# Attention with a three-bank ring in PSUM, and hashes in the banks of the row maxima

**Profiler page.** One profiled execution on the slowest core, in us unless ns is written; L12 is line 12 of the kernel. 1 busy time (PEld: TensorE's weight loads), 2 busy tenths in 40 slices (PEclk: granted clock), 3 DMA queues, 4 the chain that ended last, 5 costly groups with the idle time before them and its releaser, 6 DMA issues.

```text
span 632.4 us, 9795 instructions
## 1 busy us (share of the span) xinstructions
PE 579.3 (92%) x2896; PEld 436.5 (69%) x2897; DVE 393.0 (62%) x626; ACT 290.9 (46%) x446; POOL 229.4 (36%) x164
## 2 busy tenths in 40 slices
PE   2779999999999999999999999877999999999983
PEld 0556565566556556788888888766888888888862
DVE  2747788887788845645555667774646565664420
ACT  1245645456555453433443625633546445455310
POOL 4267879788797785100001302110010010001010
PEclk9998999999999999999999999979999999999997
DMA  6698485957768930699200102556664665572100
GB/s 185 161 244 223 118 226 141 244 160 227 192 159 233 311 118 1 213 371 356 96 0 1 67 18 92 201 193 230 201 224 164 206 247 189 184 232 100 33 6 33
DMA packets 49146, 104.32 MB, mean 165 GB/s; under 512 B 7501, under 2 KB 10445, under 8 KB 49104
## 3 DMA queue, kind: packets, MB, share of 16 engines
q1 hardware_dynamic: 41536, 91.57, 46.9%
q10 hardware_dynamic: 5328, 5.91, 3.7%
q0 software_dynamic: 2240, 6.31, 2.6%
HBM read 52.15 MB, written 32.62 MB: 134 GB/s over the span
## 4 chain that ended last, share of the span: by engine, by line
PE 79%; DVE 8%; ACT 3%; issue 3%; DMA 2%; SPq 2%; ACTq 1%; POOL 0%; DVEq 0%; POOLq 0%
PE PS L539 9%; PE PS L725 5%; PE PS L727 5%; PE PS L726 5%; PE PS L666 5%; PE PS L527 5%; PE PS L668 5%; PE PS L667 5%; PE PS L507 4%; PE PS L528 4%; PE PS L612 3%; DVE at_rec L836 3%; PE PS L570 3%; PE PS L572 3%; PE PS L614 3%; PE PS L613 3%
## 5 line engine op out<-in xcount | busy, mean ns | idle before, releaser
L1245 ACT ACTIVATE at_PT<-PS 128x384 f32<-128x384 f32 x192 | 84.7, 489 | 87.0 <-PE PS L528 86.3
L1511 POOL TENSOR_TENSOR at_acc<-at_acc,at_PT 128x768 f32<-128x768 f32 x64 | 108.1, 1689 | 11.1 <-ACT at_PT L1245 5.2
L815 DVE TENSOR_REDUCE sb_nm<-PS 128x1 f32<-128x768 f32 x96 | 89.6, 949 | 25.7 <-PE PS L507 22.8
L1175 DVE TENSOR_TENSOR at_W<-at_raw,at_W 128x2048 f32 (+1 forms) x28 | 63.0, 2288 | 42.5 <-ACT at_W L1334 42.2
L1570 POOL DMA_INDIRECT out<-at_yb,sb_to x16 | 15.8, 986 | 188.8 <-DVE at_yb L1187 188.8
L527 PE MATMUL PS<-at_A,at_B 102*128 102x384 f32 x192 | 75.2, 392 | 4.6 <-ACT at_PT L1245 4.6
L539 PE MATMUL PS<-at_PT,at_V 128*64 128x385 f32 x384 | 68.5, 489 | 6.1 <-DVE at_xT L847 4.8
L1334 ACT ACTIVATE at_W<-at_raw 128x2048 f32 (+1 forms) x32 | 59.8, 1907 | 23.1 <-issue 23.1
L528 PE MATMUL PS<-at_A,at_B 128*128 128x384 f32 x192 | 67.3, 351 | 0.0
L507 PE MATMUL PS<-at_B,at_A 76*128 76x384 f32 x192 | 58.0, 391 | 6.8 <-DMA at_B<-at_HB 4.8
L836 DVE RECIPROCAL at_rec<-at_rec 128x128 f32<-128x128 f32 x48 | 42.9, 926 | 34.1 <-ACT at_rec L1251 34.1
(11 more groups left out here) (168 smaller groups left out, 1092.0 us busy)
## 6 DMA issues: line engine op xcount, KB each, us to landing
at_raw<-w SPq DMA_DIRECT2D x32, 1024.0 KB, 6.0
rows_by_expert<-at_blank SPq DMA_DIRECT2D x5, 2570.0 KB, 24.0
rows_by_expert<-at_empty SPq DMA_DIRECT2D x4, 1542.0 KB, 7.4
at_A<-at_H SPq DMA_DIRECT2D x32, 192.0 KB, 2.7
rows_by_expert<-at_empty SPq DMA_DIRECT2D x11, 514.0 KB, 4.7
at_B<-at_H SPq DMA_DIRECT2D x28, 192.0 KB, 3.7
at_stg<-w_solu SPq DMA_DIRECT2D x16, 256.0 KB, 4.3
at_XS<-rows_by_expert ACTq DMA_DIRECT2D x16, 256.0 KB, 2.6
```

Of the source, the lines that this page charges most:

```text
L815: dve.tensor_reduce(nm[:, col:col + 1], slot(h, j), AX.XY, ALU.max, negate=True).then_inc(s_nm, 1)
L1245: fn(PT[:, kt, g, 0:HALF], PS[:, STB + g, 0:HALF], ACT.Exp, scale=SCALE).then_inc(s_exp, 1)
L1511: pool.tensor_tensor(total, PT[:, 0, :, 0:HALF] if kt == 1 else total, PT[:, kt, :, 0:HALF], ALU.add).then_inc(s_acc, 1)
```

**Timings so far.**

| what | value |
|---|---|
| time, median of 3 runs | 636.93 us (635.82 to 637.64) |
| profiled execution | 634.21 us, span 632.4 us |
| PE busy | 579.3 us (92%) |
| DVE busy | 393.0 us (62%) |
| ACT busy | 290.9 us (46%) |
| POOL busy | 229.4 us (36%) |

**Reference program.**

```python
q_bits = (np.einsum('bhsd,dk->bhsk', q, proj) > 0)     # k_bits likewise; 6 bits -> bucket
mask = q_bucket[:, :, :, None] == k_bucket[:, :, None, :]
scores = np.where(mask, scale * np.matmul(q, k.transpose(0, 1, 3, 2)), -1e9)
attn = np.exp(scores - np.max(scores, axis=-1, keepdims=True))
attn = attn / (np.sum(attn, axis=-1, keepdims=True) + 1e-09)
out = np.matmul(attn, v)                                # 2 x 8 heads, 768 x 768 scores, head size 64
```

**Change tried.** The scores, the sums and the turned maxima now take banks 4, 5 and 7 in turn (`ring`); each use waits for the reader of the use three places before it. ScalarE copies the turned maxima to SBUF (`maxima_out`), and VectorE places them from there. A hash takes one turn of the two pairs of banks that the leading products use; `hash_bits` moves to the front of VectorE's work for a head. GpSimd's `weights_low` comes after all additions of a head, where it came after the first. The waits for the last output transfers move from GpSimd to the end of SyncE's program.

```diff
-        STB, PVB, RB = 4, 6, 7
+        PVB, RB, RING_BANKS = 6, 7, (4, 5, 7)
         def slot(h, j):
-            n = (TILES * h + j) % 2
+            n = turn_of(h, j) % 2
             return PS[:, 2 * n:2 * n + 2, 0:HALF]
+        def turn_of(h, j):
+            return TILES * h + j + sum(TILES * (2 * p - 2) + 4 <= TILES * h + j for p in range(2, PAIRS))
+        def ring():
+            uses = [("turned", 0)]
+            for h in range(HEADS):
+                for kt in range(KT):
+                    uses += [("score", h, kt, 0), ("score", h, kt, 1)]
+                    if kt == 2:
+                        uses += [("sums", h - 1)] * (h > 0) + [("turned", h + 1)] * (h + 1 < HEADS)
+            return uses + [("sums", HEADS - 1)]
+        def bank_of(*use):
+            return RING_BANKS[(place_in_ring[use] + 2) % 3]
+        def ring_free(eng, *use):
+            if place_in_ring[use] < 3:
+                return
+            kind, n, *rest = ring_uses[place_in_ring[use] - 3]
+            if kind == "score":
+                eng.wait_ge(s_exp, 2 * (KT * n + rest[0]) + rest[1] + 1)
+            elif kind == "sums":
+                eng.wait_ge(s_sum, n + 1)
+            else:
+                eng.wait_ge(s_mr, n + 1)
+        def free_slot(eng, h, j):
+            i, hash_before = TILES * h + j, {TILES * (2 * p - 2) + 4: p for p in range(2, PAIRS)}
+            if i in hash_before:
+                eng.wait_ge(s_nm, i)
+            elif i - 1 in hash_before:
+                eng.wait_ge(s_bits, hash_before[i - 1] + 1)
+            else:
+                wait(eng, s_nm, i - 1)
+        def hash_bank(p):
+            return 2 * ((TILES * (2 * p - 2) + 4 + p - 2) % 2)
...
+            when = rare_slots(sp)
+            for s in range(SLOTS - RARE - 2, SLOTS):
+                with when(s):
+                    sp.wait_ge(e_out[s % 2], 16 * (s // 2 + 1))
...
             def leading(h, j):
-                wait(pe, s_nm, TILES * h + j - 1)
+                free_slot(pe, h, j)
...
             def turn_maxima(h):
                 pe.wait_ge(s_mm, h + 1)
-                wait(pe, s_sum, h - 1)
+                ring_free(pe, "turned", h)
...
             def products(h, kt):
-                    wait(pe, s_exp, 2 * (KT * h + kt) + g - 1)
-                    mm(PS[:, STB + g, 0:HALF], B1[t][0:ROWS, at_k], A1[t][0:ROWS, at_g], start=True, stop=False)
+                    bank = bank_of("score", h, kt, g)
+                    ring_free(pe, "score", h, kt, g)
+                    mm(PS[:, bank, 0:HALF], B1[t][0:ROWS, at_k], A1[t][0:ROWS, at_g], start=True, stop=False)
...
             def sums(h):
                 pe.wait_ge(s_acc, (KT - 1) * (h + 1))
-                pe.wait_ge(s_bits, min(PAIRS, 2 + h // 2 + 1))
-                pe.wait_ge(s_mc, min(HEADS, h + 2))
+                ring_free(pe, "sums", h)
...
                 if h % 2 == 0 and h // 2 + 2 < PAIRS:
-                    pe.wait_ge(s_mc, h + 2)
-                    hashes(h // 2 + 2, RB)
+                    pe.wait_ge(s_nm, TILES * (h + 2) + 3)
+                    hashes(h // 2 + 2, hash_bank(h // 2 + 2))
...
             def place_maxima(h):
-                dve.wait_ge(s_mt, h + 1)
+                dve.wait_ge(s_mr, h + 1)
                 dve.tensor_tensor(A1[h % SETS][MAXROW:ROWS, :].rearrange("p (j q) -> p j q", j=TILES),
-                                  PS[0:TILES, RB, 0:P].unsqueeze(1).broadcast_to([TILES, TILES, P]),
+                                  mrow[h % 2][0:TILES, :].unsqueeze(1).broadcast_to([TILES, TILES, P]),
...
             for h in range(HEADS):                       # VectorE
+                if h % 2 == 1 and h // 2 + 2 < PAIRS:
+                    hash_bits(h // 2 + 2, hash_bank(h // 2 + 2))
                 if h + 1 < HEADS:
                     maximum(h + 1, TILES - 2)
                     maximum(h + 1, TILES - 1)
                     maxima(h + 1)
-                if h % 2 == 1 and h // 2 + 2 < PAIRS:
-                    hash_bits(h // 2 + 2, RB)
...
+            def maxima_out(h):                           # ScalarE, behind sums_out(h - 2)
+                act.wait_ge(s_mt, h + 1)
+                wait(act, s_mc, h - 1)
+                fn(mrow[h % 2][0:TILES, :], PS[0:TILES, bank_of("turned", h), 0:P], ACT.Copy).then_inc(s_mr, 1)
...
             for h in range(HEADS):                       # GpSimd
                 if h % 2 == 1 and h // 2 + 2 < PAIRS:
                     low_parts(h // 2 + 2)
-                add(h, 1)
+                for kt in range(1, KT):
+                    add(h, kt)
                 weights_low(h)
-                for kt in range(2, KT):
-                    add(h, kt)
...
                     put(s, s % 2)
-                    if s >= SLOTS - RARE - 2:
-                        pool.wait_ge(e_out[s % 2], 16 * (s // 2 + 1))
```

More of the change, by code:

```diff
@@ L232, in build @@
         PT = PT.rearrange("p (k g q) -> p k g q", k=KT, g=2)
+        mrow, w = many("mrow", (w + 7) // 8 * 8, 2, P)
         empty = at("empty", mid - 2 * DM, [P, ROW])
@@ L283, in build @@
         ld_v = [sem(f"ld_v{c}") for c in range(2)]
-        (s_hash, s_bits, s_slot, s_nm, s_mm, s_mt, s_mc, s_st, s_exp, s_acc, s_pv, s_rb, s_sum, s_rec,
+        (s_hash, s_bits, s_slot, s_nm, s_mm, s_mt, s_mc, s_st, s_exp, s_acc, s_pv, s_rb, s_sum, s_mr, s_rec,
          s_fin, s_ones, s_zeros) = [sem(n) for n in ("s_hash", "s_bits", "s_slot", "s_nm", "s_mm", "s_mt", "s_mc",
-                                            "s_st", "s_exp", "s_acc", "s_pv", "s_rb", "s_sum", "s_rec", "s_fin", "s_ones", "s_zeros")]
+                                            "s_st", "s_exp", "s_acc", "s_pv", "s_rb", "s_sum", "s_mr", "s_rec", "s_fin", "s_ones", "s_zeros")]
         m_xh = sem("m_xh")
@@ L320, in slot @@
         def slot(h, j):
-            n = (TILES * h + j) % 2
+            n = turn_of(h, j) % 2
             return PS[:, 2 * n:2 * n + 2, 0:HALF]
+        def turn_of(h, j):
[8 more added lines that the diff above has]
+            return uses + [("sums", HEADS - 1)]
+        place_in_ring = {use: n for n, use in enumerate(ring())}
+        ring_uses = ring()
+        def bank_of(*use):
[20 more added lines that the diff above has]
+            return 2 * ((TILES * (2 * p - 2) + 4 + p - 2) % 2)
         def set_of(h):
@@ L512, in turn_maxima @@
                 pe.wait_ge(s_mm, h + 1)
-                wait(pe, s_sum, h - 1)
-                m = pe.transpose(PS[0:TILES, RB, 0:P], mm_[:, h % 2 * TILES:(h % 2 + 1) * TILES], ident)
+                ring_free(pe, "turned", h)
+                m = pe.transpose(PS[0:TILES, bank_of("turned", h), 0:P], mm_[:, h % 2 * TILES:(h % 2 + 1) * TILES], ident)
                 m.then_inc(s_mt, 1)
@@ L525, in products @@
                     at_g = slice(g * HALF, (g + 1) * HALF)
-                    wait(pe, s_exp, 2 * (KT * h + kt) + g - 1)
-                    mm(PS[:, STB + g, 0:HALF], B1[t][0:ROWS, at_k], A1[t][0:ROWS, at_g], start=True, stop=False)
-                    mm(PS[:, STB + g, 0:HALF], B2[t][:, at_k], A2[t][:, at_g],
+                    bank = bank_of("score", h, kt, g)
+                    ring_free(pe, "score", h, kt, g)
+                    mm(PS[:, bank, 0:HALF], B1[t][0:ROWS, at_k], A1[t][0:ROWS, at_g], start=True, stop=False)
+                    mm(PS[:, bank, 0:HALF], B2[t][:, at_k], A2[t][:, at_g],
                        start=False, stop=True).then_inc(s_st, 1)
@@ L545, in sums @@
                 pe.wait_ge(s_acc, (KT - 1) * (h + 1))
-                pe.wait_ge(s_bits, min(PAIRS, 2 + h // 2 + 1))
-                pe.wait_ge(s_mc, min(HEADS, h + 2))
+                ring_free(pe, "sums", h)
                 for g in range(2):
-                    m = mm(PS[g * D:(g + 1) * D, RB, 0:HALF], cst[:, C_ONE:C_ONE + D],
+                    m = mm(PS[g * D:(g + 1) * D, bank_of("sums", h), 0:HALF], cst[:, C_ONE:C_ONE + D],
                            acc[h % 2][:, g * HALF:(g + 1) * HALF], start=True, stop=True)
@@ L649, in _ @@
             pe.wait_ge(s_exp, 2 * KT * HEADS)
+            pe.wait_ge(s_sum, HEADS)
             def turn_first():
@@ L1244, in weights_of @@
                     act.wait_ge(s_acc, (KT - 1) * (h - 1) + max(kt, 1))
-                fn(PT[:, kt, g, 0:HALF], PS[:, STB + g, 0:HALF], ACT.Exp, scale=SCALE).then_inc(s_exp, 1)
+                fn(PT[:, kt, g, 0:HALF], PS[:, bank_of("score", h, kt, g), 0:HALF], ACT.Exp, scale=SCALE).then_inc(s_exp, 1)
             def sums_out(h):
@@ L1250, in sums_out @@
                 wait(act, s_fin, h)
-                fn(rec, PS[:, RB, 0:HALF], ACT.Copy, bias=EPS).then_inc(s_sum, 1)
+                fn(rec, PS[:, bank_of("sums", h), 0:HALF], ACT.Copy, bias=EPS).then_inc(s_sum, 1)
+            def maxima_out(h):
+                act.wait_ge(s_mt, h + 1)
+                wait(act, s_mc, h - 1)
+                fn(mrow[h % 2][0:TILES, :], PS[0:TILES, bank_of("turned", h), 0:P], ACT.Copy).then_inc(s_mr, 1)
             def high_parts(p):
@@ L1295, in _ @@
```

(3 more changed lines are left out.)

**Effect.** Run time stayed within half a per cent, up by 0.40%.

The changed kernel takes 638.58 us (median of 20 runs, 635.45 to 641.81) against 636.71 us of the kernel before (20 runs, 633.84 to 638.62): a ratio of 1.0040, 95% interval 1.0026 to 1.0054. It is slower by 0.4%, where 628 us had been forecast.

The account below looks back on a forecast made before the run. No engine was full; a loop through several engines set each head's period. Gains of 0.65 us (odd) and 0.5 (even) over some 14 heads gave 8 us, plus 1 us for the last heads: 628 us, between 621.5 and 634.

Parts of the forecast that it names:

- third score bank: Attention heads: a third bank lets the exponential be a step late, worth up to 0.85 us a head.
- the hash's move: Odd heads: with the hash in a slot bank, the sums' 1.15 us wait for the hash bits goes, in six heads.
- ScalarE's copy of the turned maxima: Attention heads: ScalarE's new copy falls into a gap and costs nothing.
- unchanged 7.1 us: VectorE from the sums' copy (160.48) to the first of four maxima (167.6): almost no gap, not shortened.
- the loop that sets the period: Per head: TensorE's sums, ScalarE's copy, VectorE's reciprocals, placing and next maximum, which frees the next head's bank; 13.4 us.
- 0.65 us for an odd head and 0.5 for an even one: Attention part: gain per head, of 13.4 us, over some 14 heads, 8 us in all.
- The way to a slower kernel that the prediction named: Leading scores behind the hash's turn wait for a maximum, the next for hash bits; 643 us; chance of slower 0.06.
- 1.5 us in six heads: Price of TensorE losing its lead to the hash's turn, bank stalls merely moved to VectorE; time then 643 us.
- its reordering: GpSimd's work in attention heads: the reordering and SyncE's last waits are worth under 0.5 us.

**Why the prediction was wrong.**

**The main cause.** The prediction forecast a gain of 9 us from a third score bank and from the hash's move, and the kernel got 0.4% slower (638.58 against 636.71 us). What took the gain is the new copy of the turned maxima to SBUF. Because of it VectorE's placing (it writes the turned maxima into an operand of the products, once a head) has two SBUF inputs and waits for the GpSimd addition under way: it takes 1.95 us on average over the 16 heads, 0.95 before. The copy alone, put into the kernel before, made it 13.9 us slower (649.5 against 635.6 us). The changed kernel with the placing's operand in PSUM again, the copy still there, took 626.6 us. With GpSimd filling its tile in place of four of the five additions of a head, so that it reads nothing, the placing took 0.95 us in 15 of 16 heads though both its inputs stayed in SBUF.

**The step that failed.** The prediction said that ScalarE's copy of the turned maxima falls into a gap and costs nothing, and it took VectorE's stretch from the end of the sums' copy to the end of the first maximum behind the placing as an unchanged 7.1 us. The copy itself was indeed cheap: 0.27 us each, in ScalarE's gap. Its effect on the reader was not counted. In the changed kernel the same stretch runs from 148.65 to 156.41: 7.8 us. With the operand in PSUM again it takes 6.8 us (155.86 to 162.61), so the placing's wait added 1.0 us to a stretch that the rest of the change had shortened by 0.4. The prediction had itself put this stretch in the loop that sets the period, so most of the added time went into the time of the kernel.

**The loop, in numbers.** From the first reciprocal of a head to that of a later one is the time of the heads between. For one pair of heads, the rows of VectorE's timeline of the kernel before, of the one after, of the one with the operand in PSUM, and of the one where GpSimd fills:

```profile
160.52 1.76 DVE L836 RECIPROCAL at_rec<-at_rec 128x128 f32<-128x128 f32 x2 [0.66 <-ACT at_rec L1251]
...
187.68 1.76 DVE L836 RECIPROCAL at_rec<-at_rec 128x128 f32<-128x128 f32 x2 [0.66 <-ACT at_rec L1251]
```

```profile
163.00 1.76 DVE L890 RECIPROCAL at_rec<-at_rec 128x128 f32<-128x128 f32 x2 [0.32 <-ACT at_rec L1305]
...
190.73 1.76 DVE L890 RECIPROCAL at_rec<-at_rec 128x128 f32<-128x128 f32 x2 [0.33 <-ACT at_rec L1305]
```

```profile
155.89 1.76 DVE L894 RECIPROCAL at_rec<-at_rec 128x128 f32<-128x128 f32 x2 [1.78 <-ACT at_rec L1309]
...
181.98 1.76 DVE L894 RECIPROCAL at_rec<-at_rec 128x128 f32<-128x128 f32 x2 [1.76 <-ACT at_rec L1309]
```

```profile
156.91 1.76 DVE L890 RECIPROCAL at_rec<-at_rec 128x128 f32<-128x128 f32 x2 [0.96 <-ACT at_rec L1305]
...
183.01 1.76 DVE L890 RECIPROCAL at_rec<-at_rec 128x128 f32<-128x128 f32 x2 [0.96 <-ACT at_rec L1305]
```

A pair takes 27.16 us before, 27.73 after, 26.09 with the operand in PSUM, and 26.10 with the operand in SBUF and GpSimd filling: two ways to end the placing's wait, and the same period. The wait is thus worth 1.64 us a pair (27.73 less 26.09), 0.82 of the 1.0 us by which each placing grew, and the rest of the change gains 1.07. VectorE's idle time before these reciprocals (0.32 us after, 1.78 with the operand in PSUM) does not measure this wait. It differs because a smaller instruction ahead of them, which prepares the maxima and has both inputs in SBUF too, waited as well: 1.77 against 0.32 us. With GpSimd filling it took 1.14 us, the idle time was 0.96, and the pair was as short, so that wait only used up slack.

**What was right.** The third bank ended the waits for the exponential (42 waits of 9.4 us in 200 us became 4 of 0.8), and the sums of odd heads start without the wait for the hash bits (1.15 us before them became 0.24). The prediction counted 0.65 us for an odd head and 0.5 for an even one, 1.15 a pair; the kernel with the operand in PSUM gained 1.07 a pair, and 9.0 us in all (635.6 to 626.6, with an interval of 6.0 to 12.3). That this equals the forecast 9 us is in part luck. The kernel holds GpSimd's new order too, two of its placings still waited, and no run separates the bank from the hash. Another wait also grew: TensorE's wait for VectorE's output before the products by V grew from 3.4 to 9.6 us in the same 200 us, and was 9.5 with the operand in PSUM.

**The way to a slower kernel that the prediction named was another one.** It feared that the hash's turn in the slot banks costs TensorE its lead. The hash does wait in the changed kernel, 0.72 us at 156.47, but for the late maximum. With the hash left in the slot banks and the placing short, the kernel took 626.6 us. The price of that way does not come out of its own terms either: 1.5 us in six heads are 9 us, which on the 636.9 us of the kernel before is 646, where the prediction gave 643.

**GpSimd's order.** The prediction gave its reordering less than 0.5 us. With the old order put back alone the changed kernel took 641.1 us, 1.0085 times the kernel before, against 1.0040 times with the new one: the reordering helps by some 3 us. The cause is the same wait. The placing's duration (shortest, median and longest, in ns) with the new order, then with the old:

```profile
L882 DVE TENSOR_TENSOR at_A<-at_mrow,sb_cst x16: 1215/1945/2457, 25.5 to 234.7; 6x768 fp32r<-6x768 f32 x16
```

```profile
L882 DVE TENSOR_TENSOR at_A<-at_mrow,sb_cst x16: 1302/2280/2285, 25.8 to 236.8; 6x768 fp32r<-6x768 f32 x16
```

With the old order the addition had begun only 0.2 us ahead of the placing, where it was 0.55, so more of it was left to wait for. Two medians longer by 0.335 us make 0.67 a pair, and the pair took 28.40 us in place of 27.73, 0.67 longer. What the order is worth when the placing doesn't wait, which is what the prediction priced, no run shows.

**What the profile could have told.** The kernel before has in every head a small VectorE instruction whose inputs both lie in SBUF, the one that prepares the maxima (128 x 6). It took 0.166 us at the median and 1.247 at most, and one such row stood in the stretch read for the prediction:

```profile
154.74 3.64 POOL L1500 TENSOR_TENSOR at_Re<-at_Re,at_H 128x768 fp32r<-128x768 f32 x2
157.18 1.23 DVE L822 SCALAR_TENSOR_TENSOR sb_mm<-sb_nm 128x6 f32<-128x6 f32 x1
```

This row of 1.23 us begins during GpSimd's two subtractions, which end at 158.38, and ends with them; the prediction didn't ask why it was long.

The Trainium skill, page "SBUF — State Buffer", section "Who interferes with whom", says that a VectorE instruction with two SBUF inputs contends with a GpSimd instruction that reads SBUF, and not with one that only writes it. These runs agree: 1.95 us beside additions, 0.95 us beside a fill.

**What to carry to other kernels.**

Before an operand is moved from PSUM to SBUF to free a bank, look at who reads it: if that VectorE instruction gets a second SBUF input and GpSimd is busy reading SBUF, price it at its own time plus the rest of the GpSimd instruction under way, not at the time that it takes before the move. Then ask whether it lies in the loop that sets the period. A short instruction whose longest case is many times its median, as 0.166 and 1.247 us here, is a sign in a profile that such waits may occur.

**What the runs showed of the hardware.**

The same 6 x 768 placing took 0.95 us with one input in PSUM, beside GpSimd's additions too (949 to 951 ns, 16 times), and 1.2 to 2.5 us with both in SBUF beside GpSimd's additions and subtractions. Its duration was set by the GpSimd instruction under way when it began: it ended 0.81 to 0.82 us after that one, 16 times of 16 in the changed kernel. The additions paid too: 1.80 in place of 1.69 us on average. With GpSimd filling instead of adding, the placing from SBUF took 0.95 us in 15 heads and 1.76 in the one where it met GpSimd's subtractions. In 14 of the 15 GpSimd's next instruction that reads SBUF, the low part of the weights, began while the placing ran, and there it was GpSimd that waited: 1.53 us on average over the 16 heads, where the changed kernel has 1.28.
